# Turned key blocks of the first four jobs: issued by GpSimd in place of SyncE, with other places for turns and loads

**Trace summary.** One profiled execution on the slowest core, in us unless ns is written; L12 is line 12 of the kernel. 1 busy time (PEld: TensorE's weight loads), 2 busy tenths in 40 slices (PEclk: granted clock), 3 DMA queues, 4 the chain that ended last, 5 costly groups with the idle time before them and its releaser, 6 DMA issues.

```text
span 881.5 us, 16119 instructions
## 1 busy us (share of the span) xinstructions
PE 866.6 (98%) x6174; PEld 718.0 (81%) x6174; DVE 616.2 (70%) x1082; ACT 584.4 (66%) x1002; POOL 61.6 (7%) x73
## 2 busy tenths in 40 slices
PE   8699999999999999999999999999999999999998
PEld 7588888888888888888888888888888888888886
DVE  7879744555554445341244799999898898898886
ACT  5657555555455555544565887887887877877874
POOL 1212111111111111110000000000000000000000
PEclk9999999999999999999999999999999999999999
DMA  9766432223333221200233201101101001000001
GB/s 255 210 189 200 150 117 68 69 68 110 96 101 105 68 69 44 70 13 1 98 101 90 90 19 36 37 1 36 37 1 37 36 1 37 36 1 0 36 1 36
DMA packets 38529, 61.09 MB, mean 69 GB/s; under 512 B 3314, under 2 KB 14322, under 8 KB 38450
## 3 DMA queue, kind: packets, MB, share of 16 engines
q1 hardware_dynamic: 38450, 60.04, 22.1%
HBM read 45.35 MB, written 14.68 MB: 68 GB/s over the span
## 4 chain that ended last, share of the span: by engine, by line
PE 95%; DMA 3%; DVE 0%; issue 0%; ACT 0%; SPq 0%; ACTq 0%; DVEq 0%
PE ps L1143 44%; PE ps L1160 44%; PE ps L1116 2%; PE ps L1086 2%; PE ps L1112 2%; DMA kt_scratch<-work 1%; DMA work<-kt_scratch 1%; PE ps L1133 1%; DMA work<-fkq 1%; DMA work<-f_tok 1%; DVE work L891 0%; SPq L307 0%; DVE work L800 0%; DVE work L833 0%; DVE work L806 0%
## 5 line engine op out<-in xcount | busy, mean ns | idle before, releaser
L1143 PE MATMUL ps<-xs,w_hi 128*128 128x512 f32 x1152 | 358.7, 393 | 1.7 <-DVE xs L903 1.7
L1143 PEld LDWEIGHTS ps<-xs,w_hi 128*128 128x128 f32 x1152 | 214.8, 188 | 47.1 <-issue 2.1
L1143 PE MATMUL ps<-xs,w_lo 128*128 128x512 f32 x576 | 225.0, 391 | 0.0
L1160 PE MATMUL ps<-g_hi,w_hi 128*128 128x512 f32 x576 | 224.3, 389 | 0.0
L1160 PE MATMUL ps<-g_lo,w_hi 128*128 128x512 f32 x576 | 224.1, 389 | 0.0
L1160 PE MATMUL ps<-g_hi,w_lo 128*128 128x512 f32 x576 | 224.0, 389 | 0.0
L914 DVE TENSOR_TENSOR g_lo<-gb,g_hi 128x512 fp32r<-128x512 f32 x92 | 64.2, 698 | 202.1 <-ACT gb L627 202.1
L616 ACT ACTIVATE rb<-ps 128x512 f32<-128x512 f32 x96 | 57.4, 598 | 171.2 <-PE ps L1143 171.2
L1143 PEld LDWEIGHTS ps<-xs,w_lo 128*128 128x128 f32 x576 | 108.4, 188 | 23.0
L1160 PEld LDWEIGHTS ps<-g_hi,w_hi 128*128 128x128 f32 x576 | 108.3, 188 | 22.5
L1160 PEld LDWEIGHTS ps<-g_lo,w_hi 128*128 128x128 f32 x576 | 108.3, 188 | 22.5
(11 more groups left out here) (84 smaller groups left out, 739.4 us busy)
## 6 DMA issues: line engine op xcount, KB each, us to landing
work<-fkq SPq DMA_DIRECT2D x68, 224.0 KB, 3.8
stage<-w SPq DMA_DIRECT2D x24, 384.0 KB, 3.1
work<-v_tok SPq DMA_DIRECT2D x22, 256.0 KB, 4.0
kt_scratch<-work SPq DMA_DIRECT2D x20, 256.0 KB, 3.0
work<-kt_scratch SPq DMA_DIRECT2D x20, 256.0 KB, 4.3
x_scratch<-yo SPq DMA_DIRECT2D x6, 768.0 KB, 4.7
xs<-x_scratch SPq DMA_DIRECT2D x6, 768.0 KB, 4.7
out<-work SPq DMA_DIRECT2D x17, 256.0 KB, 2.1
```

The source lines that it names most:

```text
L1143: ins = nc.tensor.matmul(bank, w[:, f, k * P:(k + 1) * P], xs[:, half, part, k, :], start=k == 0 and i == 0, stop=k == KT - 1 and i == 2)
L1160: ins = nc.tensor.matmul(ps[:, 5 + d, :], w[:, f, cols], g[:, slot, :], start=f == 0 and i == 0, stop=f == NF - 1 and i == 2)
```

**Timings so far.**

| what | before |
|---|---|
| time, median of 3 runs (lowest to highest) | 881.49 us (880.77 to 884.48) |
| the profiled execution: its own time / its span | 883.23 us / 881.5 us |
| PE (matmul) busy | 866.6 us, 98% of the span |
| DVE busy / ACT busy / POOL busy | 616.2 / 584.4 / 61.6 us |
| PE busy from 24.0 to 28.3 us of the span | 4.28 of 4.30 us |
| PE busy from 28.3 to 36.5 us | 4.95 of 8.20 us |
| PE busy from 36.5 to 45.0 us | 5.92 of 8.50 us |
| PE busy from 45 to 200 us | 155.00 of 155.00 us |
| DMA share from 0 to 24 / 24 to 28.3 / 28.3 to 36.5 us | 0.92 / 0.27 / 0.82 |
| store of a turned key block (256 KB), issue to landing, median | 3.0 us |
| load of a turned key block (256 KB), issue to landing, median | 4.3 us |

**Task.**

```python
def _attn_ref(q, k, v, f_logit):
    f = 1.0 / (1.0 + np.exp(-f_logit))
    state = np.zeros((B, H, D, D))
    for t in range(S):
        state = f[:, :, t, :, None] * state + np.einsum('bhd,bhe->bhde', k[:, :, t], v[:, :, t])
        y[:, :, t] = np.einsum('bhd,bhde->bhe', q[:, :, t], state)
    return y

x = attn_out.transpose(0, 2, 1, 3).reshape(B * S, H * D)
h = x @ w_in;  x = np.maximum(h, 0.0) ** 2 @ w_out            # first block
h = x @ w_in2; x = (h * np.tanh(softplus(h))) @ w_out2        # second block
```

**Modification.** The stores and loads of turned keys of jobs 0 to 3 are issued by GpSimd (`first_keys_out`, `first_keys_in`), between its own operations of job 4, and counted on semaphores of their own. SyncE keeps those of jobs 4 and later, and its load of keys 5 comes one iteration later. On VectorE the turn of job 1 stands before the low part of weight 1, and that of job 3 in iteration 1 and not 0. The hunks that only name the new semaphores are left out.

```diff
@@ -256,6 +257,12 @@
 
         def kt_rows(j):
             return kb[:, 1, :, :] if j == B - 1 else kt[:, j % 2, :, :]
+
+        def key_tokens(j):
+            return ktT[:, j % 2, :].rearrange("p (i x) -> p i x", i=4)
+
+        def kept_keys(j):
+            return kt_d[j % 2].rearrange("(i c) (b x) -> (c b) i x", i=4, b=4)
 
         def key_block(j, i):
             return ktT[:, j % 2, P * i:P * i + P].rearrange("p (n c) -> p n c", c=Q)
@@ -343,16 +350,16 @@
 
             def store_keys(j):
                 sp.wait_ge(s_["turned"], j + 1)
-                if j >= 2:
-                    sp.wait_ge(kT_in[j % 2], 16 * (j // 2))
+                if j < B + 2:
+                    sp.wait_ge(kT_first_in[j % 2], 32)
+                else:
+                    sp.wait_ge(kT_in[j % 2], 16 * ((j - B) // 2))
                 sp.dma_start(kt_d[j % 2], turned(j)).then_inc(s_["kT_kept"], 16)
 
             def load_keys(j):
-                sp.wait_ge(s_["kT_kept"], 16 * (B if j in (2, 3) else j + 1))
-                if j >= 2:
-                    sp.wait_ge(s_["kv_done"], j - 1)
-                sp.dma_start(ktT[:, j % 2, :].rearrange("p (i x) -> p i x", i=4),
-                             kt_d[j % 2].rearrange("(i c) (b x) -> (c b) i x", i=4, b=4)).then_inc(kT_in[j % 2], 16)
+                sp.wait_ge(s_["kT_kept"], 16 * (j - B + 1))
+                sp.wait_ge(s_["kv_done"], j - 1)
+                sp.dma_start(key_tokens(j), kept_keys(j)).then_inc(kT_in[j % 2], 16)
 
             def load_w(u):
                 w = w1 if u < NF else w2
@@ -409,15 +416,9 @@
                     store_keys(j)
                 if k == 0:
                     load_f(5)
-                    load_keys(1)
-                if k == 1:
-                    store_keys(2)
-                    store_keys(3)
+                if k == 2:
                     load_k(5)
-                    load_keys(2)
-                if k == 2:
                     load_v(4)
-                    load_keys(3)
                 if k == NF - 2:
                     load_w(NF)
                     load_w(NF + 1)
@@ -465,10 +466,7 @@
             load_k(4)
             load_q(4)
             load_w(3)
-            store_keys(0)
             load_q(5)
-            load_keys(0)
-            store_keys(1)
             for k in range(SPLIT):
                 iteration(k)
 
@@ -539,7 +537,30 @@
                 nc.gpsimd.tensor_tensor(eb[0:R, j % 2, :, :], mb[0:R, j % 2, :, :], pb[0:R, j % 2, :, :],
                                         ALU.mult).then_inc(s_["gp_ready"], 1)
 
-            for j in range(B, NJ):
+            def first_keys_out(j):
+                pool.wait_ge(s_["turned"], j + 1)
+                if j >= 2:
+                    pool.wait_ge(kT_first_in[j % 2], 16)
+                nc.gpsimd.dma_start(kt_d[j % 2], turned(j)).then_inc(s_["kT_first"], 16)
+
+            def first_keys_in(j):
+                pool.wait_ge(s_["kT_first"], 16 * (j + 1 if j < 2 else B))
+                if j >= 2:
+                    pool.wait_ge(s_["kv_done"], j - 1)
+                nc.gpsimd.dma_start(key_tokens(j), kept_keys(j)).then_inc(kT_first_in[j % 2], 16)
+
+            pool.wait_ge(s_["w_hi_ready"], 1)
+            first_keys_out(0)
+            first_keys_in(0)
+            first_keys_out(1)
+            first_keys_in(1)
+            first_keys_out(2)
+            decayed_keys(B)
+            first_keys_out(3)
+            residual(B)
+            first_keys_in(2)
+            first_keys_in(3)
+            for j in range(B + 1, NJ):
                 decayed_keys(j)
                 residual(j)
 
@@ -574,7 +595,7 @@
                 act.wait_ge(s_["sums_done"], B)
                 act.wait_ge(f_in[j % 2], 16 * (j // 2 - 1))
                 if j == B + 1:
-                    act.wait_ge(s_["kT_kept"], 16 * B)
+                    act.wait_ge(s_["kT_first"], 16 * B)
                 e = eb[0:R, j % 2, :, :]
                 nc.scalar.activation(e, fb[0:R, 0, :, :], ACT.Exp, scale=-1.0).then_inc(s_["exped"], 1)
                 act.wait_ge(s_["exped"], j - B + 1)
@@ -588,7 +609,7 @@
                 wait(act, s_["gp_ready"], j - B - 1)
                 act.wait_ge(s_["pc_ready"], j - 1)
                 if j == B:
-                    act.wait_ge(s_["kT_kept"], 32)
+                    act.wait_ge(s_["kT_first"], 32)
                 if j == B + 1:
                     act.wait_ge(s_["g1_ready"], 4)
                 nc.scalar.activation(pb[0:R, j % 2, :, :], e, ACT.Exp, scale=-1.0).then_inc(s_["p_ready"], 1)
@@ -841,9 +862,11 @@
                 if j == 2:
                     dve.wait_ge(s_["sums_done"], B)
                 if j == 3:
-                    dve.wait_ge(s_["kT_kept"], 32)
-                if j >= B:
-                    dve.wait_ge(s_["kT_kept"], 16 * j)
+                    dve.wait_ge(s_["kT_first"], 32)
+                if j == B:
+                    dve.wait_ge(s_["kT_first"], 16 * B)
+                if j > B:
+                    dve.wait_ge(s_["kT_kept"], 16 * (j - B))
                 new = turned(j).rearrange("p (b n c) -> p n b c", b=4, n=NP)
                 old = kt_rows(j)
                 if j >= B:
@@ -956,9 +979,8 @@
                     mask(j)
                 if 0 <= k < NT:
                     g1_lo(k)
-                if k == 0:
-                    turned_keys(2)
-                    turned_keys(3)
+                if k < 2:
+                    turned_keys(2 + k)
                 if k == 3:
                     state(0)
                     state(1)
@@ -1017,8 +1039,8 @@
             weights_lo(0)
             x1_lo(2)
             x1_lo(3)
+            turned_keys(1)
             weights_lo(1)
-            turned_keys(1)
             weights_lo(2)
             for k in range(SPLIT):
                 iteration(k)
@@ -1120,7 +1142,10 @@
             def increments(j):
                 if j >= NJ - B:
                     return
-                pe.wait_ge(kT_in[j % 2], 16 * (j // 2 + 1))
+                if j < B:
+                    pe.wait_ge(kT_first_in[j % 2], 16 * (j // 2 + 1))
+                else:
+                    pe.wait_ge(kT_in[j % 2], 16 * ((j - B) // 2 + 1))
                 if j < B:
                     pe.wait_ge(s_["a_out"], 3)
                     pe.wait_ge(s_["xs_split"], 1)
```

More of the change, by code:

```diff
@@ L191, in attention_ffn @@
             exped inv_f scanned logged p_ready ends_kept kt_ready gp_ready qp_ready qt_ready pc_ready
-            turned kT_kept kt_zeroed a_done a_out y_done kv_done s_added s_ready
+            turned kT_kept kT_first kt_zeroed a_done a_out y_done kv_done s_added s_ready
             mx_kept mx_out mx_in mx_reduced flag_ready
@@ L205, in attention_ffn @@
         kT_in = [sem(f"kT_in{i}") for i in range(2)]
+        kT_first_in = [sem(f"kT_first_in{i}") for i in range(2)]
         v_in = [sem(f"v_in{i}") for i in range(B)]
```

**After the run.** The kernel needs nearly the same time, 0.43% more.

| what | before | after |
|---|---|---|
| time, median of 20 runs each (lowest to highest) | 882.08 us (880.15 to 884.48) | 885.76 us (882.17 to 887.66) |
| ratio after / before, 95% interval | | 1.0043 (1.0034 to 1.0052) |
| the profiled execution: its own time / its span | 883.23 / 881.5 us | 886.89 / 885.1 us |
| PE waits for keys, whole span | 3.7 us in 3 waits | 7.0 us in 2 waits |
| PE wait for the states before the scores of job 4 | 2.2 us | none |

What follows compares the result with a forecast made beforehand. TensorE was taken as the bound. Scores of job 4 starting at 41.5 instead of 44.5 us save 3.0 us: 881.5 - 3.0 = 878.5 us, range 874.8 to 883.5.

Steps and rivals of the forecast that it cites:

- What bounds, and where the change acts: TensorE bounds, busy for 98% of the span; the change acts between 19 and 45 us, with some 7.3 us at stake.
- From a queue of its own, store 0 lands near 24 us, load 0 near 28, load 1 at 32 to 33: Key transfers issued by GpSimd at about 19.5 us avoid SyncE's queue, where store 0 took 7.73 us; load 1 just in time.
- Load 2 lands near 40 to 41 us: Load 2 follows store 3 on GpSimd, behind the residual of 1.93 us; TensorE could use it at 38.
- The turn of job 3 now comes at about 32 us and delays load 2: VectorE's later turn of job 3 gives part back: store 3 lands at 36 to 37 us, load 2 follows it.
- The waits before increments 0 and 1, 3.3 us, mostly go: TensorE's waits for keys before increments 0 and 1, 3.3 us together, mostly go because the loads land earlier.
- Weights 4 and 5 come earlier, ScalarE waits less for them: SyncE is no longer held, so weights 4 and 5 load earlier and ScalarE waits less; no size given.
- The new wait hides the wait for the states, the slow products mostly stay: Waiting for load 2 hides 2.2 us for states before job 4's scores; a 2 to 3 us gap keeps slow products.
- The strongest way to the other side: GpSimd's chained transfers each take over 1 us more than SyncE's; load 2 lands near 46 us, kernel ends near 885.

**Why the prediction was wrong.**

- **What bounds, and where the change acts: right.** TensorE was named as the bound, with its last large gaps between 24 and 45 us. From 56 us on the two kernels run alike, with the 3.7 us that arose before.
- **From a queue of its own, store 0 lands near 24 us, load 0 near 28, load 1 at 32 to 33: this is the step that failed.** It was taken that transfers of GpSimd get their share of the DMA engines soon after issue. Store 0 was issued at 19.19 us and landed at 27.43; from SyncE it was issued at 19.23 and landed at 26.96. In the first 4.3 us it moved no packet, while SyncE's transfers held the engines at 105.9% of their share. The Trainium skill, in "DMA: Bandwidth & Descriptors", section "Queues, rings and completion order", says that each engine takes turns between the queues that have work. This trace doesn't show that in those 4.3 us; later in a burst the two queues do share. Load 0 then landed at 32.0 us and load 1 at 36.4, so that store 3, which has to wait for load 1, left at 36.95 us, where the prediction had it landed at 36 to 37. Against the kernel before this cost little, since SyncE's store 3 had left at 36.49.
- **Load 2 lands near 40 to 41 us: the same step failed once more, by over 5 us, and here it is the main cause of the loss.** Load 2 landed at 46.3 us, and at 41.7 in the kernel before. Of these 4.6 us, store 3 left 0.5 later and took 2.0 longer (4.2 instead of 2.2), load 2 was issued 0.3 instead of 0.0 after its landing, and took 1.9 longer (4.9 instead of 3.0). Load 2 is issued just as SyncE issues its own: the landing of store 3 frees ScalarE, whose result releases the features of job 6 in SyncE's list, and keys of job 5, values of job 4 and a weight follow them, all within 2 us of load 2. GpSimd's load moved its first packet 2.4 us after issue, behind these newer ones. Some 1.5 us of that it needs in empty engines too (1.45 to 1.47 in four later loads), where SyncE's load needed 1.05; the other 0.9 passed beside SyncE's packets.
- **What shows this cause.** With store 3 and load 2 alone given back to SyncE the kernel took 882.62 us, ratio to before 1.0009 (0.9996 to 1.0022), where the change has 1.0043. With store 3 moved ahead in GpSimd's list, so that load 2 left 1.6 us earlier, load 2 landed no earlier (6.9 us instead of 4.9) and the kernel took 886.87 us. So it is not the place in GpSimd's list. But in the kernel that gives them back, SyncE's other transfers also come behind load 2. Whether the issuer or this order brings the gain is not told apart.
- **A rival, VectorE's work instead of SyncE's traffic, doesn't fit.** With VectorE busy all the time and the DMA engines empty, load 0 moved its first packet 1.48 us after issue (weight 4 held back until load 0 has landed). In the same kernel, with VectorE busy for 12% and SyncE's transfers at 89%, store 2 needed 2.59 us. But traffic at the time of issue isn't a full account either: load 0 of the change moved its first packet after 1.57 us with SyncE's transfers at 101%. What sets this wait stays open.
- **The turn of job 3 now comes at about 32 us and delays load 2: no cost.** VectorE's new places with SyncE as the issuer took 882.35 us, ratio 1.0004 (0.9991 to 1.0017).
- **The waits before increments 0 and 1, 3.3 us, mostly go: half wrong.** The second went, the first grew from 1.4 to 3.8 us, since load 0 left 0.75 us later and took 4.3 us instead of 2.7. Holding weight 4 back until load 0 had landed left 3.7 us of that wait (885.29 us in all), so the freed weight loads did not cause it.
- **Weights 4 and 5 come earlier, ScalarE waits less for them: right, and worth nothing.** ScalarE's waits for weights from 18 to 60 us fell from 11.8 to 5.1 us, and its waits for TensorE rose from 5.0 to 11.8 us.
- **The new wait hides the wait for the states, the slow products mostly stay: the first was right, the second too small.** The wait of 2.2 us for the states was gone under one of 3.1 us for load 2. But the granted clock was at 0.50 in two stretches instead of one, behind gaps of 3.8 and 3.1 us, 10.2 us in all instead of 3.4. Of the 3.7 us lost, 1.1 are longer waits and 2.6 slow products, by the trace. No run isolates that share: with idle products meant for both gaps only the first was filled, a dip came ahead of them, and the kernel took 886.70 us.
- **The strongest way to the other side** came close: load 2 at 46 us and an end near 885 us, where 46.3 and 885.76 us were measured. Its reason was right in part. It had each transfer over 1 us longer; store 3 and both loads on which TensorE waited were, but store 0 was 0.5 us longer, and load 1 took 3.4 us instead of 6.05. The close number is thus partly luck. It was given a chance of 14% only, because transfers of GpSimd had no row in the trace of before, and the profile's durations of SyncE's were used for them.

How long a transfer of GpSimd takes by itself is not the surprise. The Trainium skill, in "DMA: Bandwidth & Descriptors", section "Anatomy of one DMA — SWDGE (gpsimd) path", gives about 2.0 us plus the bytes over 436 GB/s; an estimate from it for 256 KB is 2.6 us. In stretches with little or no traffic of SyncE the traces show 2.3 to 3.8 us (store 3 moved ahead in the list; loads of later jobs), so up to 1.2 us more than that estimate, and beside that traffic 4.1 to 8.8.

**What to carry to other kernels.**

A second issuer did not give transfers a way past the first one's traffic here: look at what moves when a transfer is issued, and count the packets of its queue in the first microseconds. A transfer that an engine waits for, issued at the same event as a burst of others, did best ahead of them in the list of the issuer of that burst. Follow a chain of transfers by what each one waits for: store 3 had to wait for load 1, so that its place in the list mattered little. Where the granted clock falls behind TensorE's gaps, price the slow products as well as the gap.

**What was not expected of the hardware.**

- With store 3 moved ahead, load 2, issued by GpSimd at 39.82 us, moved no packet until 42 us while SyncE's queue held the engines at 102.5%; its four neighbours were issued from 0.6 us before to 0.7 us after it. Yet in the change load 0, issued at 27.73 us with SyncE's queue at 101%, began after 1.57 us.
- In empty engines a load of GpSimd's moves its first packet 1.45 to 1.48 us after issue and a store that is issued alone 1.13 us after; a load of SyncE's took 1.05 us and a store 0.85.
- The same store of 256 KB, issue to landing: 2.1 to 3.2 us from SyncE, 4.5 to 6.3 us from GpSimd in the same jobs. The same load in a nearly empty stretch: 3.2 to 3.8 us from GpSimd, where SyncE's in company took 4.0 to 4.8.
- GpSimd's stores have stragglers: in the kernel with weight 4 held, 66 packets moved in 2 us and the last 8 took up to 2 us more, with SyncE's queue at 13.4% of the engines.
- In the kernel with idle products the granted clock was 0.60 over 24 to 28.3 us, and 0.50 from 24.1 to 27.5, behind a wait of 1.65 us. With store 3 and load 2 given back to SyncE it was 0.61 over the same stretch. The change has the same wait (1.64 us) there and a clock of 1.00. Why is open.
